# GpSimd's share of the k and v preparation is spread over the slots, q and k get two raw buffers, and the weight splits and loads move

**Profiler page.** How to read it: one execution, slowest core, us unless ns; L and a number is a source line. 1 busy time by engine, 2 the same in 40 slices (tenths; PEclk the granted TensorE clock), 3 DMA queues, 4 the chain that set the end, 5 groups by cost and what they waited for, 6 DMA issues and landing times.

```text
span 1052.0 us, 17274 instructions
## 1 busy us (share of the span) xinstructions
PE 995.9 (95%) x6506; PEld 941.6 (90%) x6506; DVE 498.1 (47%) x1218; ACT 416.4 (40%) x1012; POOL 265.2 (25%) x343
## 2 busy tenths in 40 slices
PE   2979977999999999999999999999999999999998
PEld 1758777899999999999999999999999999999997
DVE  6767756666766667663556653211211211212111
ACT  4546543555655565553334543211211211312111
POOL 7855534545444443434500000000000000000000
PEclk9989988999999999999999999999999999999999
DMA  7222231111111111102201320100100100100101
GB/s 276 103 71 81 102 140 38 61 62 62 58 32 57 61 62 62 59 4 61 61 1 47 115 81 1 31 1 1 31 0 0 30 0 0 30 0 0 30 0 31
DMA packets 23786, 51.05 MB, mean 49 GB/s; under 512 B 2092, under 2 KB 11308, under 8 KB 23720
## 3 DMA queue, kind: packets, MB, share of 16 engines
q1 hardware_dynamic: 22376, 47.04, 13.3%
q10 hardware_dynamic: 1344, 3.15, 0.9%
HBM read 45.30 MB, written 4.87 MB: 48 GB/s over the span
## 4 chain that ended last, share of the span: by engine, by line
PE 73%; DVE 8%; POOL 6%; ACT 6%; issue 6%; DMA 1%; SPq 0%; ACTq 0%; DVEq 0%; POOLq 0%
PE ps L601 29%; PE ps L611 14%; PE ps L539 14%; PE ps L554 6%; PE ps L504 3%; PE ps L478 2%; ACT probs L652 2%; PE ps L456 2%; POOL probs L372 2%; DVE probs L870 2%; PE ps L521 1%; PE ps L464 1%; POOL vv L363 1%; POOL ka L351 1%; ACT qa L645 1%
## 5 line engine op out<-in xcount | busy, mean ns | idle before, releaser
L601 PE MATMUL ps<-xc,wtile 128*128 128x384 f32 x1728 | 311.1, 337 | 0.0
L601 PEld LDWEIGHTS ps<-xc,wtile 128*128 128x128 f32 x1728 | 301.6, 188 | 5.1
L539 PE MATMUL ps<-xs,wtile 128*128 128x256 f32 x1728 | 231.2, 287 | 14.0 <-DVE prod L992 10.6
L539 PEld LDWEIGHTS ps<-xs,wtile 128*128 128x128 f32 x1728 | 216.6, 192 | 17.7 <-DVE prod L992 12.8
L1063 DVE TENSOR_TENSOR prod_c<-ps,prod_c 128x384 f32<-128x384 f32 x72 | 40.1, 558 | 293.3 <-PE ps L601 293.3
L611 PE MATMUL ps<-wod,uc 128*128 128x512 f32 x648 | 160.7, 394 | 0.0
L372 POOL TENSOR_SCALAR probs<-probs,row_inv 128x128 f32<-128x128 f32 (+2 forms) x144 | 87.1, 616 | 224.4 <-DVE row_inv L880 220.0
L652 ACT ACTIVATE probs<-probs,row_min 128x128 f32<-128x128 f32 (+2 forms) x144 | 83.8, 583 | 148.2 <-DVE row_min L870 148.2
L611 PEld LDWEIGHTS ps<-wod,uc 128*128 128x128 f32 x648 | 120.6, 188 | 23.5 <-DVE uc L1066 1.3
L554 PE MATMUL ps<-us,w 128*128 128x256 f32 x864 | 116.0, 283 | 1.0 <-DVE us L996 1.0
L554 PEld LDWEIGHTS ps<-us,w 128*128 128x128 f32 x864 | 107.8, 189 | 2.6 <-DVE us L996 1.6
(11 more groups left out here) (86 smaller groups left out, 1042.2 us busy)
## 6 DMA issues: line engine op xcount, KB each, us to landing
qk_raw<-qk SPq DMA_DIRECT2D x32, 608.0 KB, 3.8
w_raw<-w_gv SPq DMA_DIRECT2D x12, 512.0 KB, 3.4
v_raw<-v_l SPq DMA_DIRECT2D x16, 320.0 KB, 4.2
out<-act_T SPq DMA_DIRECT2D x18, 256.0 KB, 2.7
w_raw<-w SPq DMA_DIRECT2D x8, 512.0 KB, 7.6
w_raw<-w3t SPq DMA_DIRECT2D x6, 512.0 KB, 5.9
wo_raw<-wo SPq DMA_DIRECT2D x12, 256.0 KB, 2.6
wout_raw<-w_out ACTq DMA_DIRECT2D x2, 1024.0 KB, 6.8
```

What stands on the lines that cost most here:

```text
L539: mm = pe.matmul(ps[:, up_bank(n), j * CB:(j + 1) * CB], up_w(t, a, j, kt), xs[:, c % 2, b, kt, :], start=(kt == 0 and x == 0), stop=(kt = ...
L601: mm = pe.matmul(ps[:, slot + j, 0:CC], up_w(t, a, j, kt), xc[:, b, kt, :], start=(kt == 0 and x == 0), stop=(kt == KT - 1 and x == 2))
```

**Old kernel.**

| what | value |
|---|---|
| median of 3 runs | 1052.66 us (1051.95 to 1056.3) |
| the profiled execution, its own time | 1053.81 us |
| its span in the trace | 1052.0 us |
| TensorE matmul busy | 995.9 us, 95% of the span |
| VectorE, ScalarE, GpSimd busy | 498.1, 416.4, 265.2 us |
| mean granted TensorE clock | 0.988 of full |
| chain that ended last, by engine | PE 73%, DVE 8%, POOL 6%, ACT 6%, issue 6%, DMA 1% |

**Computes.**

```python
# attention: q, k, v [4, 8, 576, 64], f [4, 8, 576]; x is [2304, 512] behind it
scores = q @ k.T / sqrt(64)
cum = cumsum(log(clip(f, 1e-4, 1)), axis=-1)
scores = where(causal, -1e9, scores + cum[:, :, :, None] - cum[:, :, None, :])
x = (exp(scores - max) / (sum + 1e-9)) @ v
# first feed-forward, w1, w2 [512, 1024], w3 [1024, 1024], w_out [1024, 512]
y = ((x @ w1) * (x @ w2)) @ w3 @ w_out
# second one, gate and val [512, 1536], out [1536, 512]
yn = y / rms(y) * g
out = (silu(yn @ w_gate) * (yn @ w_val)) @ moe2_w_out
```

**Patch.** It does six things. GpSimd gives each slot one piece behind its scaling: `head_k_lo` of the odd head in slot 0, `pair_v` in slot 1, the two copies of k in slot 2, `head_k_lo` in slot 3, and the copies for the next odd head in slot 4. `qk_raw` has two buffers with a semaphore each, and a load waits for the head before the last one. The masks `band` and `band4` become one tile of 768 columns, read by VectorE through a strided view; the odd rows of q move in the host's layout and `qa`, `qb` lose 64 columns. The high parts of w1 and w2 go from GpSimd to ScalarE, and the last four splits of w_out from GpSimd to ScalarE and VectorE. The loads of w_out and w3 go from ScalarE's queue to SyncE's, behind the log-decay. ScalarE runs one `Ln` on a constant first.

```diff
 # SyncE
-                if h >= 1:
-                    sp.wait_ge(qb_ready, h)
-                    sp.wait_ge(k_ready, h)
-                sp.dma_start(qk_raw[:, :], qk[h]).then_inc(qk_in, 16)
+                if h >= 2:
+                    sp.wait_ge(qb_ready, h - 1)
+                    sp.wait_ge(k_ready, h - 1)
+                sp.dma_start(qk_raw[:, h % 2, :], qk[h]).then_inc(qk_in[h % 2], 16)
...
             load_qk(0)
+            load_qk(1)
             load_v(0)
             sp.wait_ge(parted, 2)
             for h in range(2):
...
+                sp.dma_start(wout_raw[:, 4 * h:4 * h + 4, LO, :],
+                             w_out[h * DM:(h + 1) * DM, :].rearrange("(i p) n -> p i n", p=P)).then_inc(wout_in[h], 16)
+                load_w3(h)
-            load_qk(1)
...
-                if grp == 1 and p + 1 < PAIRS:
+                if grp == 0 and p + 1 < PAIRS:
                     load_qk(2 * p + 2)
                     load_v(p + 1)
+                if grp == 2 and p + 1 < PAIRS:
+                    load_qk(2 * p + 3)
                 if grp == 3 and p + 1 < PAIRS:
                     load_cum(2 * p + 2)
-                if grp == 4 and p + 1 < PAIRS:
-                    load_qk(2 * p + 3)
 # GpSimd
             for s in range(GROUPS):
                 p, grp = divmod(s, 5)
-                if grp == 0 and p >= 1:
-                    head_k(2 * p + 1)
+                normalise(s)
+                if grp == 0:
+                    head_k_lo(2 * p + 1, s)
+                if grp == 1 and p + 1 < PAIRS:
+                    pair_v(p + 1)
+                if grp == 2 and p + 1 < PAIRS:
+                    head_k(2 * p + 2)
+                if grp == 3 and p + 1 < PAIRS:
+                    head_k_lo(2 * p + 2, s)
+                if grp == 4 and p + 1 < PAIRS:
+                    head_k(2 * p + 3)
-                normalise(s)
...
-                for i in ((4, 5), (6, 7))[s - 1] if s in (1, 2) else ():
-                    wout_part(i)
-                if grp == 3 and p + 1 < PAIRS:
-                    head_k(2 * p + 2)
-                if grp == 4 and p + 1 < PAIRS:
-                    pair_v(p + 1)
-                if s in W12_SLOT:
-                    w12_hi_part(W12_SLOT.index(s))
 # ScalarE
             def weights(s):
-                for i in ((0, 1), (2, 3))[s] if s < 2 else ():
+                for i in range(2 * s, 2 * s + 2) if s < 4 else ():
                     wout_hi_part(i)
...
+            act.wait_ge(warm, 1)
+            act.activation(row_inv[:, 0:1], row_sum[:, 0:1], ACT.Ln).then_inc(warm, 1)
...
-            act.dma_start(w3_raw[0][:, :], w3t[0]).then_inc(w3_in[0], 16)
-            act.dma_start(wout_raw[:, 4:8, LO, :],
-                          w_out[DM:2 * DM, :].rearrange("(i p) n -> p i n", p=P)).then_inc(wout_in[1], 16)
-            act.dma_start(w3_raw[1][:, :], w3t[1]).then_inc(w3_in[1], 16)
...
+                if s in W12_SLOT:
+                    w12_hi_part(W12_SLOT.index(s))
 # VectorE
-                        src, mask = ps[:, SC + i, 0:n], band[:, BANK - n:BANK]
+                        mask = masks[:, TRIANGLE - 192 * t:TRIANGLE + 192].rearrange("p (b n) -> p b n", n=192)[:, :, 0:P]
+                        src, dst = (x.rearrange("p (b n) -> p b n", n=P) for x in
+                                    (ps[:, SC + i, 0:n], probs[:, s % 2, off:off + n]))
...
             def weights(s):
-                for i in ((0, 1), (2, 3))[s] if s < 2 else ():
+                for i in range(2 * s, 2 * s + 2) if s < 4 else ():
                     wout_lo_part(i)
```

More of the change, by code:

```diff
@@ L96, in fused_kernel @@
     GATE_STEP = {STEPS - 6 + t: t for t in range(6)}
+    JOINT, TRIANGLE, MASK_W = BANK, S, 768
     CC = 384
@@ L131, in fused_kernel @@
         ATT = place[0]
[L132 to L135, removed]
+        masks, _ = at("masks", [P, MASK_W], F32)
+        qa, _ = at("qa", [P, 2, QW], F32R)
+        qb, _ = at("qb", [P, 2, QW], F32R)
         ka, _ = at("ka", [P, 2, S], F32R)
         kb, _ = at("kb", [P, 2, S], F32R)
-        qk_raw, _ = at("qk_raw", [P, QW + S], F32)
+        qk_raw, _ = at("qk_raw", [P, 2, QW + S], F32)
         v_raw, _ = at("v_raw", [P, 5, 2, D], F32)
@@ L180, in fused_kernel @@
         padded, clipped = sem("padded"), sem("clipped")
+        warm = sem("warm")
         f_in, logged, summed, parted, cum_saved = (sem(n) for n in ("f_in", "logged", "summed", "parted", "cum_saved"))
         g_in = sem("g_in")
-        qk_in, v_in = sem("qk_in"), sem("v_in")
+        qk_in = [sem("qk_in_A"), sem("qk_in_B")]
+        v_in = sem("v_in")
         cum_in = [sem("cum_in_A"), sem("cum_in_B")]
@@ L196, in fused_kernel @@
         wout_hi, wout_lo = sem("wout_hi"), sem("wout_lo")
-        wout_pool_hi, wout_pool_lo = sem("wout_pool_hi"), sem("wout_pool_lo")
         w3_in = [sem(f"w3_in{i}") for i in range(4)]
@@ L282, in _ @@
             for h in range(2):
-                sp.wait_ge(padded, 5 * h + 1)
+                sp.wait_ge(padded, 3 * h + 1)
                 for part in range(2):
@@ L343, in head_k, with head_k_lo @@
                 side = h % 2
-                pool.wait_ge(qk_in, 16 * (h + 1))
+                raw = qk_raw[:, side, QW:QW + S]
+                pool.wait_ge(qk_in[side], 16 * (h // 2 + 1))
                 if h >= 2:
                     pool.wait_ge(score_ps, free_after(h))
[L347 to L351, removed]
+                pool.tensor_copy(ka[:, side, :], raw).then_inc(k_hi, 1)
+                pool.wait_ge(k_hi, 2 * h + 1)
+                pool.tensor_copy(kb[0:64, side, :], raw[0:64, :]).then_inc(k_hi, 1)
+                pool.wait_ge(k_hi, 2 * h + 2)
+            def head_k_lo(h, s=-1):
+                if s >= 0:
+                    pool.wait_ge(normed, units_to(s))
+                low = ka[64:128, h % 2, :]
+                pool.tensor_tensor(low, qk_raw[64:128, h % 2, QW:QW + S], low.bitcast(F32),
+                                   ALU.subtract).then_inc(k_ready, 1)
                 pool.wait_ge(k_ready, h + 1)
@@ L372, in normalise @@
                     pool.tensor_scalar(x, x, row_inv[:, col:col + 1], 1.0, ALU.mult, ALU.mult).then_inc(normed, 1)
[L374 to L384, removed]
+            joint = masks[:, JOINT:JOINT + 64]
+            triangle = masks[:, TRIANGLE:TRIANGLE + P]
+            pool.memset(masks[:, :], 0.0).then_inc(masked, 1)
             pool.memset(ident[:, :], 0.0).then_inc(masked, 1)
[L387 to L390, removed]
+            pool.wait_ge(masked, 2)
+            pool.affine_select(out=triangle, in_=triangle, compare_op=ALU.is_ge, fill=MASK,
                                base=0, pattern=[[-1, P]], channel_multiplier=1).then_inc(consts, 1)
@@ L393, in _ @@
                                base=0, pattern=[[-1, P]], channel_multiplier=1).then_inc(consts, 1)
-            head_k(0)
[L396 to L405, removed]
+            pool.affine_select(out=probs[:, 1, 0:64], in_=joint, compare_op=ALU.is_ge, fill=MASK,
+                               base=-64, pattern=[[-1, 64]], channel_multiplier=1).then_inc(masked, 1)
+            pool.affine_select(out=joint, in_=joint, compare_op=ALU.is_ge, fill=MASK,
+                               base=0, pattern=[[-1, 64]], channel_multiplier=1).then_inc(masked, 1)
@@ L407, in _ @@
+            pool.memset(probs[:, :, S:S + 64], 0.0).then_inc(consts, 1)
+            pool.wait_ge(masked, 4)
+            pool.wait_ge(consts, 3)
+            pool.tensor_copy(masks[64:128, JOINT:JOINT + 64], probs[64:128, 1, 0:64]).then_inc(consts, 1)
+            pool.wait_ge(consts, 4)
+            head_k(0)
+            head_k_lo(0)
+            head_k(1)
+            pair_v(0)
             for s in range(GROUPS):
                 p, grp = divmod(s, 5)
-                if grp == 0 and p >= 1:
-                    head_k(2 * p + 1)
+                normalise(s)
[9 more added lines that the diff above has]
+                    head_k(2 * p + 3)
@@ L411, in _ @@
                 if s == 0:
-                    pair_v(0)
-                normalise(s)
-                if s == 0:
-                    head_k(1)
                     pool.memset(ones[:, :], 1.0).then_inc(consts, 1)
                     pool.memset(eps_col[:, :], 1e-6).then_inc(consts, 1)
-                for i in ((4, 5), (6, 7))[s - 1] if s in (1, 2) else ():
-                    wout_part(i)
-                if grp == 3 and p + 1 < PAIRS:
-                    head_k(2 * p + 2)
-                if grp == 4 and p + 1 < PAIRS:
-                    pair_v(p + 1)
@@ L439, in scores @@
                 if s in (0, 2):
-                    pe.wait_ge(padded, 5 if s == 0 else 10)
+                    pe.wait_ge(padded, 3 if s == 0 else 7)
                 if grp == 0:
@@ L453, in scores @@
                         for side in range(2):
-                            c0 = QW - 64 if side == 0 else QW - 128
                             for x, (qx, kx) in enumerate(((qa, ka), (qb, kb))):
```

(48 more changed lines are left out.)

**Outcome.** Run time went down by 1.4%.

| | before | after |
|---|---|---|
| median | 1054.13 us (4 runs) | 1039.15 us (1038.62 to 1039.72, 4 runs) |
| ratio, 95% interval | | 0.9858 [0.9833, 0.9883] |
| span in the trace | 1052.0 us | 1036.7 us |
| chain that ended last: PE, DVE, POOL, ACT | 73, 8, 6, 6% | 84, 6, 0, 5% |
| mean granted TensorE clock | 0.988 | 0.992 |

What follows compares the result with a forecast made beforehand. The prediction took the attention's first half to be bound by a slot's round trip through all engines, not TensorE. Start 3, borders 7.5 and clock 2, minus 1 lost, gave 11.5 us less: 1041 us, range 1030 to 1049 us.

Steps and rivals of the forecast that it cites:

- added work: Eight copies of about 1 us come to ScalarE and four splits of w_out to busy VectorE: 1 us lost.
- The borders of the pairs: First half, some five borders: k and v pieces no longer before the new pair's first scaling; 1.5 us each, 7 to 8.
- From 200 us on nothing can be won: From 200 us on TensorE is busy 49.33 of 50 us at full clock; nothing much lost if added work fits.
- The start: Second head's load issued at once with two buffers, partly offset by weights behind the log-decay: about 3 us, early Ln included.
- the way in which the prediction saw it end slower: Late weight loads hold ScalarE and VectorE in the first slots, borders stay bound by VectorE: 1059 us; slower 0.06.
- The clock: TensorE's granted clock, 0.90 to 0.93 from 60 to 200 us, falls less deep: 2 us won.
- the round trip of a slot through all engines: Bounds the attention's first half instead of TensorE, which idles for 20.9 of 140 us from 60 to 200 us.

**Why the prediction came out right, and which of its reasons did not.**

The time was forecast at 1041 us and measured at 1039.15 us. That the sum came out is luck: its largest term was not what brought the time, and the main cause stood in it as a loss.

**The main cause: VectorE no longer waits for GpSimd's copies of w1 and w2.** The prediction took the eight copies that move to ScalarE as added work, and with four splits of w_out counted 1 us lost. That is the step that failed, in sign. With the move of these copies alone, in the kernel before, the time fell from 1052.83 to 1044.70 us, by 8.1 us; with the copies alone put back on GpSimd, everything else changed, it rose from 1039.15 to 1050.49 us, by 11.3 us. And with the copies on GpSimd but one slot earlier it was 1040.21 us. So the order in the queues matters most, not the engine or its time: the copy stood behind the scaling and the k or v piece of its slot on GpSimd, VectorE's subtraction stood in order waiting for it (8.7 us between 60 and 200 us before, 0.4 us after), and behind the subtraction stood the masks of the next slot. In one slot before the change, scores that were done at 154.31 us got their masks at 161.56 us, and TensorE, which waited for a product of the first feed-forward that stood behind them, ran dry for 5.72 us.

The Trainium skill, "Perfetto Trace Analysis", section "Tensor Engine Instruction (MATMUL, LD_WEIGHTS)", says of the three engines beside TensorE that "ACT/DVE/GPSIMD are strict FIFO" (first in, first out: each works off its instructions in order). The trace agrees: in those 7.25 us VectorE sat idle for 3.46 us with the masks ready behind the waiting subtraction.

The row that would have told this was in sight. In the chain that ended last, before the change, the copy on GpSimd (0.99 us from 131.15 us) is followed, after 1.2 us without a named wait, by VectorE's masks:

```profile
133.42 0.56 DVE probs L870
```

The prediction counted the copy as the tail of the border and did not ask who waited for it.

**The borders of the pairs: wrong for the first half, and smaller than forecast over the whole.** The prediction gave the k and v pieces that no longer stand before the scaling of a pair's first slot 7 to 8 us in the first half. With the old order of these pieces put back, and all else changed, the kernel took 1041.18 us against 1039.15 and 1039.27 us with the new order: 2 us. The 95% intervals of the ratios overlap (0.9866 to 0.9903 against 0.9833 to 0.9883), so the 2 us rest on the traces: the way from slot 28 of the attention's 80 slots to slot 79, by the starts of their first exps, takes 288.0 to 288.4 us in all three traces with the old order and 284.4 to 284.7 us in all four with the new one, some 3.5 us less. In the first half the new order loses instead: it is 2.2 us behind the old one at slot 28. Why it loses there was not tried, and neither was the new order by itself, with the copies still on GpSimd and all else as before.

**"From 200 us on nothing can be won": wrong.** The prediction went by the 49.33 of 50 us for which TensorE was busy there. But up to 480 us the rest adds up to 4.6 us of idle time (1.8 us after the change), and that is where the new order pays: TensorE's waits from 200 to 480 us are nine short ones of together 4.4 us with the old order put back, and two of together 1.2 us with the new one.

**The start: about the forecast 3 us, but not as forecast.** The prediction counted on an earlier load of the second head and an early Ln. Step by step from the kernel before, the copies bring 8.1 us (1052.83 to 1044.70), then everything else except the order of k and v 3.5 us (to 1041.18: raw buffers, loads, masks, early Ln, splits of w_out), then the order 2.0 us (to 1039.15). The parts of the middle step were not taken apart, and the intervals of its two ends just overlap; by the starts of the exps in the traces of these two ends it lies in the first ten slots (5.3 us at slot 10, some 5.8 us at slots 28 and 79; more than 3.5 us, since the trace with the copies alone is of the slowest of its four runs).

The changed kernel's first exp comes 4.2 us earlier than before, but its fifth slot 1.7 us later. The loads of the next pair do not explain this: they are issued 2.8 us earlier than before (v at 21.86 instead of 24.63 us). GpSimd's wait for v, which it now splits in the second slot, explains little: with this split moved behind its load the fifth slot came at 39.55 instead of 39.74 us and the time was 1039.27 us, since a wait of 2.6 us for the splits of w_out, some of them newly on VectorE and ahead of that slot's masks, stepped in. So the way in which the prediction saw it end slower, weights that hold the first slots, shows here in part; but the 1059 us that it gave for it had no working, and by the middle step the start as a whole did not lose.

With the copies back on GpSimd the start and the order together are worth only 2.3 us (1052.83 to 1050.49), less than the 5.5 us or so that they bring once the copies are out of the way. By the starts of the exps that run is 1.5 us ahead of the kernel before at slot 20 and 0.4 us at slot 28: in the slots between, where VectorE stands waiting, most of what was won ahead of them is lost again.

**The clock: right in direction, not separable.** The prediction counted 2 us for it. The granted clock between 60 and 200 us rose from 0.91 to 0.96, but what this is worth by itself no run shows: with the copies on GpSimd one slot earlier it was 0.93, and the kernel 1 us slower by the medians.

**What bounds the first half: right that it is not TensorE.** Its idle time between 60 and 200 us fell from 20.9 to 13.9 us. The prediction named the round trip of a slot through all engines; the runs show one wait in it, VectorE's for the copies, and leave the rest of it open.

**What to carry to other kernels.**

When an engine with time to spare makes a part that a second engine needs in its own queue, look up what stands behind that need: a copy of 1 us, late behind other work, let the next slot's masks wait for up to 3.5 us, though neither engine was busy for three quarters of the time. Place the producer a slot before the consumer, or on the engine that comes free first; here both won most of the time (1040.21 and 1039.15 us). In a chain of waits read the row behind the costly piece before the piece itself, since the one that waits names the cause.

**What the runs showed of the hardware that was not expected.**

Where a copy on GpSimd and a subtraction on VectorE overlap, the one that comes second takes longer. GpSimd's timeline of the changed kernel, about 150 us:

```profile
149.74 0.67 POOL L355 CAST ka<-qk_raw 128x576 fp32r<-128x576 f32 x1
150.47 1.54 POOL L358 CAST kb<-qk_raw 64x576 fp32r<-64x576 f32 x1
```

and VectorE's:

```profile
149.81 1.68 DVE L940 TENSOR_TENSOR wtile<-w_raw,wtile 128x1024 fp32r<-128x1024 f32 x1
```

GpSimd's copy of 64x576 takes 0.66 us undisturbed and 1.54 us here, VectorE's subtraction 1.23 us undisturbed and 1.68 us here. The Trainium skill, "SBUF — State Buffer", section "Who interferes with whom", says that a VectorE instruction with two inputs in SBUF contends with a GpSimd instruction that reads SBUF, and calls the port pair that the two engines share an exclusive lock. The durations agree to within 0.15 us: VectorE's subtraction starts while the first copy still has 0.60 us to run, and is 0.45 us longer than undisturbed; the second copy, begun at 150.47 us, ends at 152.01 us, which is 0.52 us after the subtraction, where 0.66 us would be its whole undisturbed time. The first copy, which came before the subtraction, took its usual 0.67 us.
